# First tile's attention: outputs in banks of the FFN sums, weights split ahead of the groups, loads and stores in another order

## The diff under test

In the first tile the outputs of a group go to `acc_ps` bank j (`y_early`) in place of `y_ps`, and its `multiply` no longer waits for `yt_ready`. Therefore all sixteen weight pieces are split before the first outputs: twelve (`EARLY`) ahead of the first group's scores, four behind them. In the loop over groups, the scores of the next group are issued ahead of the present group's outputs, on both engines. The stores of x, the first loads of x and the load of natural half 3 move from ScalarE's queue to SyncE's; on SyncE the first coefficient store and loads go ahead of the load of natural half 2, the coefficients of batch 4 go behind the first loads of x, and the transposed loads of batches 0 and 1 move up. The first transposed load waits only for the gap of `rk` that it touches, and ScalarE issues the third weight load only after it has landed.

```diff
         prods = (prod[:, 0:WIDE], prod[:, WIDE:WIDE + DIAG])
         kv_early = [h_ps[j][0:ROWS, 0:4 * HD] for j in range(2)]
+        y_early = [acc_ps[j][:, 0:2 * C] for j in range(2)]
         def natural_layout(half):
...
                     sp.dma_start(a_sb[lo:lo + BLK, par, :, lo:lo + BLK],
                                  c_d[half, par, :, n].rearrange("h j i -> j h i")).then_inc(S[f"diag_loaded{par}"], 16)
+
+            def store_x(i, b, j):
+
+                x = x_d.rearrange("(p a e) (i b t) -> i b a e p t", a=2, e=HD, b=BATCH, t=C)
+                dst = [x[i, b, a, :, 2 * j:2 * j + 2] for a in range(2)]
+                done = 2 * (BATCH * i + b) + j + 1
+                sp.wait_ge(S["zeroed"], 2)
+                ready(done, "yt_ready")
+                for a in range(2):
+                    sp.dma_start(dst[a], yt[HOFF * a:HOFF * a + HD, j]).then_inc(S[f"x_stored{j}"], 16)
+
+            def load_first_x(cols, batches, loaded):
+
+                for j in range(2):
+                    sp.wait_ge(S[f"x_stored{j}"], 32 * batches)
+                src = x_d.rearrange("(c p) (i t) -> i p c t", p=128, t=TOK)[0, :, :, cols]
+                sp.dma_start(xn[:, :, cols], src).then_inc(S[loaded], 16)
             def batch(i, b):
...
                     store_coef(half + 1)
                     load_diag(bt + 1, half + 1, 0)
+                for j in range(2):
+                    store_x(i, b, j)
             def load_x(layer, n, i):
...
                     ready(KC * n, "x_lo_ready")
+                src = (x_d if layer == 0 else z_d).rearrange("(c p) (i t) -> i p c t", p=128, t=TOK)[i]
                 if layer == 0:
-                    ready(32 * BATCH * (i + 1), "x_stored0", "x_stored1")
+                    stored = 32 * BATCH * (i + 1)
+                    if not isinstance(i, int):
+                        stored = sp.to_reg(stored)
+                        sp.wait_ge(S["zeroed"], 2)
+                    ready(stored, "x_stored0", "x_stored1")
                 else:
                     ready(16 * (i + 1), "z_stored")
-                src = (x_d if layer == 0 else z_d).rearrange("(c p) (i t) -> i p c t", p=128, t=TOK)[i]
                 sp.dma_start(xn[:], src).then_inc(S["x_loaded"], 16)
...
             load_nat(0)
+            sp.wait_ge(S["gap_zeroed"], 1)
+            load_dt(0, 0)
             sp.wait_ge(S["zeroed"], 2)
-            load_dt(0, 0)
+            load_dt(1, 1)
             load_v(0, 0)
             sp.dma_start(nat1_rk, nat_d[1, :, 0:2]).then_inc(S["nat1_loaded"], 16)
             sp.dma_start(nat1_w, nat_d[1, :, 2]).then_inc(S["nat1_loaded"], 16)
-            load_dt(1, 1)
             load_v(1, 1)
             ready(2, "dt_chain")
             load_dt(2, 2)
+            store_coef(0)
+            load_diag(0, 0, 0)
+            load_diag(1, 0, 1)
+            ready(2 * DOUBLE + 2, "dt_chain")
+            load_dt(3, 3)
             sp.wait_ge(S["prod_own"], 3)
             ready(1, "prod_ready")
             sp.dma_start(nat[:], nat_d[2]).then_inc(S["nat_loaded"], 16)
-            store_coef(0)
-            load_diag(0, 0, 0)
-            ready(2 * DOUBLE + 2, "dt_chain")
-            load_dt(3, 3)
-            load_diag(1, 0, 1)
+            store_x(0, 0, 0)
+            store_x(0, 0, 1)
             ready(2, "y_done")
             load_v(2, 0)
...
             store_coef(1)
             load_diag(2, 1, 0)
+            store_x(0, 1, 0)
+            store_x(0, 1, 1)
             ready(4, "y_done")
             load_v(3, 1)
...
             load_dt(5, 1)
             load_diag(3, 1, 1)
+            store_x(0, 2, 0)
+            store_x(0, 2, 1)
             ready(6, "y_done")
             load_v(4, 0)
             ready(8 * DOUBLE + 2, "dt_chain")
             load_dt(6, 2)
+            sp.wait_ge(S["w_lo_ready"], 4 * PIECES)
+            load_first_x(slice(0, TOK - C), BATCH - 1, "x_early")
+            store_x(0, 3, 0)
+            store_x(0, 3, 1)
+            load_first_x(slice(TOK - C, TOK), BATCH, "x_loaded")
             store_coef(2)
             load_diag(4, 2, 0)
...
             load_v(5, 1)
             load_diag(5, 2, 1)
+            sp.wait_ge(S["prod_ready"], 3 * SUMS)
+            sp.dma_start(nat[:], nat_d[3]).then_inc(S["nat_loaded"], 16)
+            store_x(1, 0, 0)
+            store_x(1, 0, 1)
             layers(sp, ffn)
             sp.wait_ge(S["z_stored"], 16 * (2 * TILES + KC - 1))
...
         @block.vector
         def _(dve):
-            nc.vector.memset(rk[HOFF - 32:HOFF], 0.0)
             nc.vector.memset(wb[HOFF - 32:HOFF], 0.0)
+            nc.vector.memset(rk[HOFF - 32:HOFF, 0:1], 0.0).then_inc(S["gap_zeroed"], 1)
+            nc.vector.memset(rk[HOFF - 32:HOFF, 1:BATCH], 0.0)
             for cleared in (*kv_early, kv_ps, y_ps[HOFF - 32:HOFF, 2 * ROWS:2 * C]):
                 nc.vector.memset(cleared, 0.0)
...
                 nc.vector.tensor_copy(ys[:, 1], acc_ps[1][:]).then_inc(S["y_dve"], 2)
-            for lv in range(4):
+            for lv in range(3):
                 scale(0, 0, 0, lv)
             dve.wait_ge(S["zeroed"], 2)
+            scale(0, 0, 0, 3)
             for n in range(SUMS):
                 own = n > 0
...
                 ins.then_inc(S["a_ready"], 1)
-            def slot1(gr, turn, i, b, j):
+            def slot1(gr, turn, i, j):
                 act.wait_ge(S["y_done"], gr + 1)
                 need(act, S[f"x_stored{j}"], 32 * turn)
-                nc.scalar.copy(yt[:, j].rearrange("p q t -> p (q t)"),
-                               y_ps[0:ROWS, 0:2 * C]).then_inc(S["yt_ready"], 1)
-                dst = x_d.rearrange("(p a e) (i b t) -> i b a e p t", a=2, e=HD, b=BATCH, t=C)
-                act.wait_ge(S["yt_ready"], gr + 1)
-                for a in range(2):
-                    act.dma_start(dst[i, b, a, :, 2 * j:2 * j + 2],
-                                  yt[HOFF * a:HOFF * a + HD, j]).then_inc(S[f"x_stored{j}"], 16)
+                y = y_early[j] if is_tile(i, 0) else y_ps
+                nc.scalar.copy(yt[:, j].rearrange("p q t -> p (q t)"), y[0:ROWS]).then_inc(S["yt_ready"], 1)
             def slot(i, b, s):
...
                     slot0(gr, b % 2, s // 2)
                 else:
-                    slot1(gr, BATCH * i + b, i, b, s // 2)
+                    slot1(gr, BATCH * i + b, i, s // 2)
             def first_state(gr):
...
                 need(act, S["h_ready"], FC * n)
                 nc.scalar.copy(x_hi[:, c], xn[:, c]).then_inc(S["x_hi_ready"], 1)
-
-            def load_first_x(cols, batches, loaded):
-
-                for j in range(2):
-                    act.wait_ge(S[f"x_stored{j}"], 32 * batches)
-                src = x_d.rearrange("(c p) (i t) -> i p c t", p=128, t=TOK)[0, :, :, cols]
-                act.dma_start(xn[:, :, cols], src).then_inc(S[loaded], 16)
             def high_first_x(cols, parts, loaded):
...
             act.dma_start(ident[:], id_d).then_inc(S["const_loaded"], 16)
             for k in range(RAW):
+                if k == 2:
+                    act.wait_ge(S["dt_loaded0"], 64)
                 load_weight(k)
             act.wait_ge(S["const_loaded"], 32)
...
             act.wait_ge(S["s_updated"], BATCH * PAIRS // 2)
             slot(0, 0, 0)
+            low_weight(EARLY)
+            for k in range(EARLY + 1, 2 * PIECES):
+                high_weight(0, k)
+                low_weight(k)
             for gr in range(2 * BATCH):
+                if gr < 2 * BATCH - 1:
+                    slot(0, (gr + 1) // 2, 2 * ((gr + 1) % 2))
                 first_state(gr)
-                if gr == 2 * BATCH - 1:
-                    load_first_x(slice(0, TOK - C), BATCH - 1, "x_early")
                 slot(0, gr // 2, 2 * (gr % 2) + 1)
-                slot((gr + 1) // 8, (gr + 1) // 2 % BATCH, 2 * ((gr + 1) % 2))
-                low_weight(EARLY + gr)
-                if EARLY + 1 + gr < 2 * PIECES:
-                    high_weight(0, EARLY + 1 + gr)
+            slot(1, 0, 0)
             high_first_x(slice(0, TOK - C), 2, "x_early")
-            load_first_x(slice(TOK - C, TOK), BATCH, "x_loaded")
-            act.wait_ge(S["prod_ready"], 3 * SUMS)
-            act.dma_start(nat[:], nat_d[3]).then_inc(S["nat_loaded"], 16)
             high_first_x(slice(TOK - C, TOK), 1, "x_loaded")
             expo(0, 0, 0)
...
                 pe.wait_ge(S["dt_chain"], 2 * DOUBLE * (bt + 1))
                 need(pe, S["a_ready"], gr)
-                need(pe, S["yt_ready"], gr)
+                if not isinstance(gr, int) or gr > 2 * BATCH:
+                    need(pe, S["yt_ready"], gr)
                 if not isinstance(gr, int) or gr > 2 * BATCH:
                     need(pe, S["s_updated"], gr + BATCH * PAIRS // 2)
...
                 pe.wait_ge(S[f"diag_loaded{par}"], 16 * NBLK * (turn + 1))
                 first = isinstance(gr, int) and gr < 2 * BATCH
-                if not first:
+                y = y_early[j] if first else y_ps
```

(19 more changed lines are left out.)

## The program it belongs to

```python
for t in range(S):                                   # attention, per batch and head
    cur = np.einsum('bhd,bhe->bhde', u[None] * kt, vt)
    y[:, :, t] = np.einsum('bhd,bhde->bhe', rt, state + cur)
    state = wt[:, :, :, None] * state + np.einsum('bhd,bhe->bhde', kt, vt)
x = y.transpose(0, 2, 1, 3).reshape(B * S, H * D)
h = x @ w_in;  x = where(h > 0, h, exp(min(h, 0)) - 1) @ w_out        # first FFN
h = x @ w_in2; x = (h / (1 + exp(-h))) @ w_out2                       # second FFN
```

## Baseline

| | before |
|---|---|
| median of 3 runs | 1028.89 us (1026.57 to 1029.56) |
| the profiled execution's own time | 1027.35 us |
| its span in the trace | 1025.2 us |
| TensorE busy, whole span | 973.6 us (95%) |
| TensorE busy from 120 to 280 us | 160 of 160 us |
| TensorE busy, 30 to 40, 40 to 50, 50 to 60 us | 2.90, 3.98, 7.97 us; granted clock 0.67, 0.50, 0.80 |
| ScalarE busy in the same stretches | 3.07, 0.82, 7.87 us |
| output copies of two successive groups of the first tile start at | 54.50 and 61.37 us |
| the eight state matmuls of a group (L857), at 59.76 us | 0.39 us |

### One profiled run, no edit

How to read it: one execution, slowest core, us unless ns; L and a number is a source line. 1 busy time by engine, 2 the same in 40 slices (tenths; PEclk the granted TensorE clock), 3 DMA queues, 4 the chain that set the end, 5 groups by cost and what they waited for, 6 DMA issues and landing times.

```text
span 1025.2 us, 24035 instructions
## 1 busy us (share of the span) xinstructions
PE 973.6 (95%) x8960; PEld 782.8 (76%) x8960; DVE 561.2 (55%) x1055; ACT 512.3 (50%) x1430; POOL 213.8 (21%) x158
## 2 busy tenths in 40 slices
PE   5377799999999999999999999999999999999998
PEld 3244678878877877877878888888888888888887
DVE  6972777776687777777653334334343343433432
ACT  4377455665566566656665446443333232332322
POOL 3660652323414241451000002430000000000000
PEclk9688899999999999999999999999999999999999
DMA  9653323332344334133301302311001010010000
GB/s 290 169 129 82 116 70 90 77 120 47 90 115 113 89 79 122 43 89 77 84 9 40 108 8 78 116 62 62 1 13 48 0 61 0 0 61 0 31 1 31
DMA packets 66631, 72.31 MB, mean 71 GB/s; under 512 B 32608, under 2 KB 47328, under 8 KB 65120
## 3 DMA queue, kind: packets, MB, share of 16 engines
q1 hardware_dynamic: 52240, 57.83, 20.0%
q10 hardware_dynamic: 14288, 13.07, 4.6%
HBM read 55.93 MB, written 14.94 MB: 69 GB/s over the span
## 4 chain that ended last, share of the span: by engine, by line
PE 91%; ACT 3%; DMA 2%; DVE 2%; issue 1%; SPq 1%; ACTq 0%
PE acc_ps L921 14%; PE h_ps L903 13%; PE h_ps L905 13%; PE h_ps L904 13%; PE acc_ps L925 13%; PE acc_ps L923 13%; PE a_ps L833 4%; PE a_ps L872 2%; PE a_ps L877 2%; PE a_ps L843 1%; PE a_ps L857 1%; PE a_ps L826 1%; ACT a_sb L655 1%; DMA coef_dram<-coef 1%; DMA rk<-dt_dram 1%
## 5 line engine op out<-in xcount | busy, mean ns | idle before, releaser
L567 DVE TENSOR_TENSOR g_lo<-h_ps,g_hi 128x512 fp32r<-128x512 f32 x192 | 132.4, 689 | 187.9 <-ACT g_hi L737 187.6
L921 PE MATMUL acc_ps<-g_hi,wout_hi 128*128 128x512 f32 x576 | 233.4, 405 | 0.0
L903 PE MATMUL h_ps<-x_hi,win_hi 128*128 128x512 f32 x576 | 226.2, 393 | 6.6 <-DVE x_lo L547 4.2
L737 ACT CAST g_hi<-h_ps 128x512 fp32r<-128x512 f32 x192 | 112.7, 587 | 227.9 <-PE acc_ps L925 210.4
L905 PE MATMUL h_ps<-x_hi,win_lo 128*128 128x512 f32 x576 | 225.6, 392 | 0.0
L904 PE MATMUL h_ps<-x_lo,win_hi 128*128 128x512 f32 x576 | 225.3, 391 | 0.0
L925 PE MATMUL acc_ps<-g_hi,wout_lo 128*128 128x512 f32 x576 | 224.8, 390 | 0.0
L923 PE MATMUL acc_ps<-g_lo,wout_hi 128*128 128x512 f32 x576 | 224.7, 390 | 0.0
L903 PEld LDWEIGHTS h_ps<-x_hi,win_hi 128*128 128x128 f32 x576 | 108.9, 189 | 31.6 <-issue 8.7
L921 PEld LDWEIGHTS acc_ps<-g_hi,wout_hi 128*128 128x128 f32 x576 | 108.1, 188 | 28.1 <-issue 5.2
L557 DVE SCALAR_TENSOR_TENSOR h_ps<-h_ps,g 128x512 f32<-128x512 f32 x96 | 67.0, 698 | 114.2 <-ACT g L732 113.9
(11 more groups left out here) (89 smaller groups left out, 979.9 us busy)
## 6 DMA issues: line engine op xcount, KB each, us to landing
nat<-nat_dram SPq DMA_DIRECT2D x10, 1152.0 KB, 7.4
rk<-dt_dram SPq DMA_DIRECT2D x48, 192.0 KB, 4.3
a_sb<-coef_dram SPq DMA_DIRECT2D x384, 2.0 KB
stage<-wt_dram SPq DMA_DIRECT2D x16, 384.0 KB, 3.1
wb<-dt_dram SPq DMA_DIRECT2D x48, 96.0 KB, 4.5
v_sb<-v_dram SPq DMA_DIRECT2D x24, 192.0 KB, 3.6
x_dram<-yt ACTq DMA_DIRECT2D x96, 48.0 KB, 1.8
z_dram<-ys SPq DMA_DIRECT2D x6, 768.0 KB, 4.5
```

The source lines that it names most:

```text
L567: nc.vector.tensor_tensor(g_lo[:, f % 2], h_ps[f % 2][:], g_hi[:, f % 2].bitcast(F32), ALU.subtract).then_inc(S["g_lo_ready"], 1)
L737: nc.scalar.copy(g_hi[:, f % 2], h_ps[f % 2][:]).then_inc(S["g_hi_ready"], 1)
L903: nc.tensor.matmul(h_ps[f % 2][:], win_hi[:, p, c, cols], x_hi[:, c], start=(c == 0), stop=False)
L921: nc.tensor.matmul(acc_ps[m][:], wout_hi[:, f // 2, f % 2, cols], g_hi[:, f % 2], start=(f == 0), stop=False)
```

## A guess before measuring

The prediction took ScalarE and TensorE taking turns to bound the first tile's groups, and TensorE at 100% the rest. Terms -9.5 + 1.5 + 2 = -6 us, a little more where waits overlap, gave 1021.5 us, range 1015 to 1028.

## Measured

The edit cost 1.8% of the run time.

| | before | after |
|---|---|---|
| median | 1028.86 us (1026.57 to 1029.56, 4 runs) | 1046.83 us (1045.30 to 1048.18, 4 runs) |
| ratio, 95% interval | | 1.0181, 1.0164 to 1.0197 |
| span of the profiled execution | 1025.2 us | 1046.0 us |

The kernel became 18.0 us slower by the medians. The two traces lie 20.8 us apart, since the profiled execution of after was the slowest of its four; what follows shows where these 20.8 us arise.

The account below looks back on a forecast made before the run.

Parts of the forecast that it names:

- a gain in the eight groups: First tile's attention before the dense FFN: period 6.87 us falls to 5.2, up to 6; seven periods save 9.5 us.
- a small loss at the start: First tile's first output: waits for all sixteen weights, so comes one or two us later; charged +1.5 us.
- a small loss for late coefficients: Before the second FFN step: next tile's coefficient loads follow the x load on the same queue; 2 us of TensorE wait.
- a rest that only shifts: Everything else: TensorE at 100%, expected only to shift; no term in the sum.
- the four weights behind the first scores: Start of first tile, after the first score copies: four weights take ScalarE 4 x 1.7 = 6.8 us.
- The path from the last output to the FFN: Last output copy to the FFN's first matmul: 9.36 us of store, load and splitting, expected to stay.
- a rival at 1033 us: Start: late weight loads, outputs beginning near 55 us, late coefficients costing 5 us more: 1033 us; slower given 0.09.

## Looking back

### Why the prediction was wrong

It forecast 1021.5 us, a gain of some 7; the kernel took 1046.83, a loss of 18.0. Its sum had a gain in the eight groups, a small loss at the start, a small loss for late coefficients, and a rest that only shifts. Below, "shift" is how much later an event comes than in the kernel before.

- **The main cause of the loss: the order on SyncE's queue, which the prediction left out.** It said that everything behind the FFN's second step is TensorE at 100% "and should only shift". It did not: the shift grew from 3.0 us at the first FFN matmul to 20.8 at the end. Stores of x and the load of natural half 3 (1152 KB, from which GpSimd forms its next products), which ScalarE had issued between its own copies, now stood behind runs of sixteen coefficient loads, each run 5.5 to 7.3 us of issue. Natural half 3 went out at 119.65 us in place of 101.81, GpSimd's products and VectorE's sums waited for it, and VectorE's gates (its part of the FFN's activation) stood behind the sums: 7.5 us between the second and the fifth FFN step in the trace. With that load alone sent ahead of the coefficient loads the kernel took 1042.71 us, 4.1 less, since the coefficients then came late. At three tile boundaries the next tile's x was loaded late, behind its store: 7.7 us in the trace. With the stores inside the FFN alone put back on ScalarE the boundaries added nothing and the kernel took 1041.60 us, 5.2 less. With only the order of the queues mended, which also sends the coefficients of batch 4 earlier, the kernel took 1031.04 us, 15.8 us less than the change.
- The Trainium skill, in "DMA: Bandwidth & Descriptors" under "Issuing engines are not separate DMA queues", says that starting transfers from several engines saves only the sequencer's time for starting them, "which is usually small relative to the DMA itself". Here that time was the larger part: sixteen loads of 2 KB took 5.5 us to issue, and the matmuls that waited for them began 1.2 us after the last issue (112.74 and 113.98 us).
- **The start was mis-sized: +1.5 us forecast, +14.7 measured.** The prediction priced the four weights behind the first scores at ScalarE's time, 4 x 1.7 us. In the program they alternate with TensorE, one piece at a time, and took 13.1 us in the traced execution, 10.5 in that of the kernel with only the queues' order mended, where TensorE's granted clock was 1.00 meanwhile in place of 0.74. With the next high part put ahead of the present low part they took 6.6 us, the price of the prediction, and the kernel 1039.98 us, 6.9 less than the change. The rest: the twelve pieces in front kept TensorE until 38.9 us, so that the first score copies came at 40.62 in place of 36.11; and the second group's score copies, 3.0 us, now stand ahead of the first output copy, which moves that copy without being a loss.
- **The groups came out as forecast.** The prediction took 5.2 us a period at the clock of the kernel before, up to 6 if TensorE is granted less, and 9.5 us for all. The first period, with the score matmuls still at 0.97 us, was 5.17 us. Then the granted clock was 0.50, the 1.2 GHz level, in every later period, where the periods of the kernel before had 1.00 and 0.75 by turns, and the period was 5.93 us against 6.87. From first to last output copy 49.2 us became 36.2. Without the 3.0 us by which the first copy moved that is a gain of 10.0 us. That this lies so near 9.5 is partly luck: the five steady periods gave 0.94 us each, 4.7 in all, and the first and the last one, which the prediction did not tell apart from them, gave the rest.
- **The path from the last output to the FFN did not stay.** The prediction kept its 9.36 us of store, load and splitting as they were. Counted from the start of the last output copy to the first FFN matmul, 9.48 us became 10.79: the last part of x was loaded 6.83 us after that copy, where it was 5.54. These 1.3 us were a term put at nothing.
- **The coefficients of batch 4: 2 us forecast, 2.6 measured** between the first and the second FFN step, of which 1.0 is the wait; the rest is TensorE's matmuls at the lower clock (0.43 us apart up to the second step, where before they were some 0.22 apart from 109 us on). This term grew when others were mended: with natural half 3 sent ahead of them the wait was 4.6 to 5.0 us.
- **What the change is worth without these losses** is less than the forecast 7: with the queues' order mended, the four weights overlapped and no wait ahead of the third weight load, the kernel took 1023.93 us, a ratio of 0.9958 (0.9940 to 0.9975) to before. In its trace the groups made up a first output copy that came 7.4 us late and ended 4.7 us early, and 4.4 us of that were left at the end: the shorter groups do come through once nothing behind them gives them back. What the wait ahead of the third weight load costs was not run alone. Without it, and with the four weights overlapped, the kernel is 7.1 us faster; the weights' order alone gave 6.9, so an estimate from these two leaves the wait next to nothing.

The prediction named a rival at 1033 us: weight loads that arrive late, so that outputs begin near 55 us, and late coefficients. Late outputs did come, and even later (first output copy at 61.34 us), but not from late loads: ScalarE waited for a weight load twice, 1.16 and 0.93 us, both among the first twelve pieces, and never among the last four. The stores and natural half 3 were not in it.

### What to carry to other kernels

When loads and stores move to another engine's queue, write down for each one what now stands ahead of it there and when that ends: the issue time of many small transfers, and every wait in program order, were passed on to all that followed here. An engine that reads at 100% busy in steady state is only safe from a change if each transfer that feeds it at its boundaries keeps its time. And a stage shared by two engines is priced by the loop between them unless the program overlaps two pieces.

### What the runs showed of the hardware that was not expected

A store of 64 KB that was issued 0.5 us behind a load of 1152 KB on the same queue took 5.0 us before the wait on it ended (98.73 to 103.75 us, in a kernel that sends natural half 3 ahead of it). In the change, where it was issued 0.5 us behind a load of 192 KB, it took 2.4 us (104.77 to 107.20 us). The kernel before had the same at its start: the first coefficient store went out 1.0 us behind a load of 1152 KB, and 9.9 us passed before the loads that read it (28.73 to 38.63 us, beside weight loads on ScalarE's queue); ahead of that load, as in the change, it took 4.1 us (25.47 to 29.55 us). Whether the queue or the transfer of the large load itself held the store was not separated.

With the weight splitting taken out of the groups, TensorE's granted clock in them was lower: 0.53 from 61 to 97 us (TensorE busy 23.4 of 36 us), where it was 0.88 from 54 to 96 us before (30.6 of 42 us). This made the group's own matmuls longer: a group's 52 to 53 score matmuls took 0.97 us before, from the third group on, and 1.34 us after, from the fourth on.
